# Dense products in halves in a unit's last stage, parts of the norm moved, and the diagonal's product made by GpSimd

## The edit

The strings of words of TensorE, ScalarE and VectorE are reordered: r0 to r3 come a stage later; `down0`/`down1` and `up0`/`up1` are halves of a `down` and an `up`, which stand between the turns of queries and keys and between those of the keys at the end; `root` is cut into `root1` and `root2`; n1, the offset, the spread and p1 are moved. The product of queries and keys for the diagonal is made by GpSimd into a buffer of its own, behind the scan, `near` has two buffers, and VectorE's sum over it comes behind the state. In the routing the bias of each token is made in the dense layer's tail, the wait for the stores of x2 moves from the end of the first block to GpSimd ahead of its first gather, the plan of the steps is made behind the placing masks, and two rounds of 24 matmuls with 32 columns become one round of 24 with 64 columns.

```diff
-PE_PREP = "tot r0 r1 r2 r3 pre q0 q1 q2 q3 k0 k1 k2 k3 tot1"
-PE_SLOT = ("1 w0 up w1 down 2 w2 up w3 down 3 w4 up r0 r1 down 4 w5 up pre r2 r3 down 5 w6 up 6 w7 "
-           "q0 q1 down 7 q2 q3 k0 k1 w8 up k2 k3 keys0 keys1 keys2 keys3 down cross0 cross1 state0 state1 tot out0 out1")
-ACT_PREP = ("squares root offset tot double squares r0 r1 r2 r3 root pre q0 q1 q2 q3 k0 k1 k2 k3 p1 offset "
+PE_PREP = "tot pre r0 r1 r2 r3 q0 q1 q2 q3 k0 k1 k2 k3 tot1"
+PE_SLOT = ("1 w0 up w1 down 2 w2 up w3 down 3 w4 up down 4 w5 up pre r0 r1 down 5 w6 up r2 r3 6 w7 down0 q0 q1 down1 q2 q3 7 "
+           "k0 k1 w8 up0 k2 k3 up1 keys0 keys1 down0 keys2 keys3 down1 cross0 cross1 state0 state1 tot out0 out1")
+ACT_PREP = ("squares root1 root2 offset tot double squares root1 root2 pre r0 r1 r2 r3 q0 q1 q2 q3 k0 k1 k2 k3 p1 offset "
             "tot1")
-ACT_SLOT = ("w0 p2 w1 soft x1 w2 p3 squares w3 soft double w4 p4 soft r0 r1 x3 w5 pre p5 r2 r3 soft "
-            "root w6 b6 spread soft w7 q0 q1 b7 q2 q3 k0 k1 offset w8 k2 k3 x5 p1 keys0 keys1 keys2 keys3 soft "
-            "cross0 cross1 tot y0 y1")
+ACT_SLOT = ("w0 p2 w1 soft x1 w2 p3 w3 soft squares w4 p4 double soft x3 root1 w5 p5 pre r0 r1 soft root2 w6 r2 r3 soft b6 w7 "
+            "q0 q1 q2 q3 b7 k0 k1 spread x5 w8 k2 k3 keys0 keys1 keys2 keys3 p1 soft offset cross0 cross1 tot y0 y1")
 DVE_PREP = "n0 n1 c1 c2 c3 c4 c5 n2 n3 diag scan n0 apply featq featk n1 c1 c2 c3 c4 c5"
-DVE_SLOT = ("1 P1 m1 soft n2 2 P2 m2 soft n3 3 P3 m3 soft n0 4 P4 m4 soft apply "
-            "5 P5 m5 soft featq featk 6 m6 7 m7 soft n1 c1 c2 c3 c4 c5 diag state0 state1")
+DVE_SLOT = ("1 P1 m1 soft n2 2 P2 m2 soft n3 3 P3 m3 soft n0 4 P4 m4 soft apply 5 P5 m5 soft featq featk 6 m6 n1 7 m7 soft "
+            "c1 c2 c3 c4 c5 state0 state1 diag")
...
-        near = sb("near", [P, 2, 2, NR])
+        near = [sb(f"near{i}", [P, 2, 2, NR]) for i in range(2)]
+        same_prod = sb("same_prod", [P, NH * NC * D])
...
-                sp.wait_ge(x2_out, 16 * NT + 16)
...
+            def diagonal(b, u):
+
+                g = b * UB + u
+                flat = "p h c d -> p (h c d)"
+                wait(pool, rows_in, (g + 1) * 128, pool_passed)
+                wait(pool, same_ready, g, pool_passed)
+                nc.gpsimd.tensor_mul(same_prod[:, :], rows[:, 0, :, :, :].rearrange(flat),
+                                     rows[:, 1, :, :, :].rearrange(flat)).then_inc(same_step, 1)
+
             def body(b):
                 for u in range(UB):
                     if not is_last(b, u):
                         scan(pool, nc.gpsimd, pool_passed, *following(b, u))
-
+                        diagonal(*following(b, u))
+
+            diagonal(0, 0)
...
                 act.activation(root[:, :], clamped[:, :], ACT.Sqrt).then_inc(inv_step, 1)
                 act.preload_act_table_set("natural_log_exp_and_others")
+
+            def inverse_of_root(b, u):
+
+                g = b * UB + u
                 act.wait_ge(inv_step, g * 3 + 1)
                 act.activation(root[:, :], root[:, :], ACT.Ln).then_inc(inv_step, 1)
...
-            def down(n, j, par, m):
-
-                pe.wait_ge(g_ready, n + 1 + FREE)
-                if j == 0:
-                    wait(pe, x2_ready, m * 2 + FREE)
-                for f2 in range(2):
+            def down(n, j, par, m, halves=(0, 1)):
+
+                if 0 in halves:
+                    pe.wait_ge(g_ready, n + 1 + FREE)
+                    if j == 0:
+                        wait(pe, x2_ready, m * 2 + FREE)
+                for f2 in halves:
                     for t in range(2):
                         mm = pe.matmul(acc[t][:, 0:DM + NE], gT[:, par, f2 * TP + t * P:f2 * TP + (t + 1) * P],
                                        w_out_sb[:, 2 * j + f2, :], start=(j == 0 and f2 == 0),
                                        stop=(j == FG - 1 and f2 == 1))
-                mm.then_inc(g_used, 1)
-
-            def up(n, j, par, p, arrived):
-
-                if arrived is not None:
-                    pe.wait_ge(weights_in, 48)
-                    pe.wait_ge(y_in, arrived)
-                wait(pe, g_ready, n - 1 + FREE)
-                if isinstance(n, int) and n == 1:
-                    pe.wait_ge(wt_ready, 1)
-                for f2 in range(2):
+                if 1 in halves:
+                    mm.then_inc(g_used, 1)
+
+            def up(n, j, par, p, arrived, halves=(0, 1)):
+
+                if 0 in halves:
+                    if arrived is not None:
+                        pe.wait_ge(weights_in, 48)
+                        pe.wait_ge(y_in, arrived)
+                    wait(pe, g_ready, n - 1 + FREE)
+                    if isinstance(n, int) and n == 1:
+                        pe.wait_ge(wt_ready, 1)
+                for f2 in halves:
                     for kk in range(KD):
                         mm = pe.matmul(ph[par][:, f2 * TP:(f2 + 1) * TP],
                                        w_in_sb[:, kk, (2 * j + f2) * P:(2 * j + f2 + 1) * P],
                                        xT[:, kk, p * TP:(p + 1) * TP], start=(kk == 0), stop=(kk == KD - 1))
-                mm.then_inc(h_done, 1)
+                if 1 in halves:
+                    mm.then_inc(h_done, 1)
...
                 if word == "diag":
-                    dve.wait_ge(rows_in, (g + 1) * 128)
-                    flat = "p h c d -> p (h c d)"
-                    dve.wait_ge(totals_ready, g + turned_totals)
-                    nc.vector.tensor_mul(prod1[:, 0:NH * NC * D], rows[:, 0, :, :, :].rearrange(flat),
-                                         rows[:, 1, :, :, :].rearrange(flat)).then_inc(same_step, 1)
                     dve.wait_ge(same_step, g + 1)
-                    nc.vector.tensor_reduce(same[:, :], prod1[:, 0:NH * NC * D].rearrange("p (n d) -> p n d", d=D), AX,
+                    nc.vector.tensor_reduce(same[:, :], same_prod[:, :].rearrange("p (n d) -> p n d", d=D), AX,
                                             ALU.add).then_inc(same_ready, 1)
                     dve.wait_ge(same_ready, g + 1)
-                    wait(dve, spreaded, g)
-                    nc.vector.tensor_mul(view(near, 0, [[BLK, NH * NC], [1, BLK]]),
+                    wait(dve, spreaded, g - 1)
+                    nc.vector.tensor_mul(view(near[u % 2], 0, [[BLK, NH * NC], [1, BLK]]),
                                          view(near_one, 0, [[0, NH * NC], [1, BLK]]),
...
+            def bias_of_tokens():
...
+                nc.vector.tensor_scalar(flag, kind, 1.0, None, ALU.is_equal).then_inc(bias_step, 1)
...
+                nc.vector.tensor_add(token_bias[:, :], token_bias[:, :], other).then_inc(bias_step, 1)
...
+                    if n == (B - 1) * PB * FG + FG:
+                        bias_of_tokens()
...
+            pool.wait_ge(x2_out, 16 * NT + 16)
...
-            for part in range(2):
-                pe.wait_ge(worth_ready, part + 1)
-                for n in range(NT):
-                    if part == 0 and n % ROWS_AT == 0:
-                        pe.wait_ge(rows_ready, n // ROWS_AT + 1)
-                    mm = pe.matmul(po[part][:, 0:32], at_row[:, n, :], worth[:, part, n, :], start=(n == 0),
-                                   stop=(n == NT - 1))
-                mm.then_inc(placed, 1)
+            pe.wait_ge(worth_ready, 2)
+            for n in range(NT):
+                if n % ROWS_AT == 0:
+                    pe.wait_ge(rows_ready, n // ROWS_AT + 1)
+                mm = pe.matmul(po[0][:, 0:64], at_row[:, n, :], worth[:, n, :, :].rearrange("p o s -> p (o s)"),
+                               start=(n == 0), stop=(n == NT - 1))
+            mm.then_inc(placed, 1)
...
             def up(i, s, x):
 
-                if x == 0:
-                    pe.wait_ge(x_taken, i + 1)
                 place = pe.value_load(which_i[0:1, bass.ds(i, 1)], min_val=0, max_val=RING - 1)
                 if x == 0:
                     need = pe.value_load(loads_i[0:1, bass.ds(i, 1)], min_val=1, max_val=NE)
                     pe.wait_ge(loaded, need)
+                    pe.wait_ge(x_taken, i + 1)
...
-            link(nc.vector.tensor_add(logits[:, :], logits[:, :], t1[:, :]))
+            link(nc.vector.tensor_add(logits[:, :], logits[:, :], token_bias[:, :]))
...
-            link(nc.vector.tensor_scalar(done_i[:, :], tiles_upto[:, :], 1.0, None, ALU.add))
...
-            nc.vector.tensor_copy(which_i[:, :], wrap[:, :]).then_inc(plan_ready, 1)
...
-            nc.vector.tensor_mul(worth[:, 0, :, :], at_tile[:, :, :], view(token, 0, [[1, NT], [0, 32]])
-                                 ).then_inc(worth_ready, 1)
+            nc.vector.tensor_mul(worth[:, :, 0:1, :].rearrange("p n o s -> p n (o s)"), at_tile[:, :, :],
+                                 view(token, 0, [[1, NT], [0, 32]])).then_inc(worth_ready, 1)
+            nc.vector.tensor_mul(worth[:, :, 1:2, :].rearrange("p n o s -> p n (o s)"), at_tile[:, :, :],
```

(86 more changed lines are left out.)

## The program it belongs to

```python
# q, k, v, a_re, a_im: (4, 8, 768, 48), float32
mag = sqrt(a_re**2 + a_im**2)
scale = minimum(mag, 0.999) / (mag + 1e-6)
for t in range(768):
    S = (a_re + 1j * a_im)[t] * scale[t] * S        # per row of the 48 x 48 state
    S_re += outer(k[t], v[t])
    y[t] = q[t] @ S_re
x = y.transpose(0, 2, 1, 3).reshape(3072, 384)
h = x @ w_in                                        # 384 x 2048
x = (maximum(h, 0) + log1p(exp(-abs(h)))) @ w_out   # 2048 x 384
logits = x @ w_gate + modality_bias[modality_id]    # 8 experts
e = argmax(logits)                                  # per token
out = softmax(logits)[e] * (maximum(x @ w1[e], 0) @ w2[e])   # 384 x 1024 x 384
```

## The kernel as it stood

| | before |
| --- | --- |
| time, median of 3 runs | 1486.47 us (1483.46 to 1487.24) |
| the profiled execution's own time | 1488.83 us |
| its span, first to last instruction | 1487.1 us |
| granted TensorE clock, mean | 0.913 of full speed |
| busy: TensorE matmuls | 1257.7 us (85%) |
| busy: VectorE | 867.3 us (58%) |
| busy: ScalarE | 662.7 us (45%) |
| busy: GpSimd | 415.8 us (28%) |
| `up` matmuls, L973, 1152 of them | 287.2 us, 401 ns each |
| `down` matmuls, L958, 768 of them | 271.3 us, 497 ns each |
| feature times decay on VectorE, L1153, 112 of them | 208.0 us, 1857 ns each |

### Profiler output for the unedited kernel

One profiled execution on the slowest core, in us unless ns is written; L12 is line 12 of the kernel. 1 busy time (PEld: TensorE's weight loads), 2 busy tenths in 40 slices (PEclk: granted clock), 3 DMA queues, 4 the chain that ended last, 5 costly groups with the idle time before them and its releaser, 6 DMA issues. The chain is left out here.

```text
span 1487.1 us, 29219 instructions
## 1 busy us (share of the span) xinstructions
PE 1257.7 (85%) x10413; PEld 877.2 (59%) x10414; DVE 867.3 (58%) x1513; ACT 662.7 (45%) x1233; POOL 415.8 (28%) x483
## 2 busy tenths in 40 slices
PE   1247879889889888898898898999769999999997
PEld 0136756656667566566676666777555555555554
DVE  6877887887787777877877875511231222222221
ACT  4364575685775755756757755533200110011000
POOL 2236326336246143262461440000001111111111
PEclk9855568999999999999999999999959999999999
DMA  3602202202203021121131110000158231010000
GB/s 90 208 17 65 49 17 65 49 29 65 56 21 76 18 61 33 36 73 43 34 76 34 33 44 1 21 19 11 63 208 297 100 110 37 25 35 25 24 16 4
DMA packets 124747, 85.09 MB, mean 57 GB/s; under 512 B 86056, under 2 KB 118902, under 8 KB 124240
## 3 DMA queue, kind: packets, MB, share of 16 engines
q1 hardware_dynamic: 120656, 74.00, 17.6%
q0 software_dynamic: 3968, 9.45, 2.0%
HBM read 70.63 MB, written 10.81 MB: 55 GB/s over the span
## 5 line engine op out<-in xcount | busy, mean ns | idle before, releaser
L973 PE MATMUL ph<-xT,w_in_sb 128*128 128x256 f32 x1152 | 287.2, 401 | 0.2 <-DVE gT L1202 0.2
L958 PE MATMUL acc<-w_out_sb,gT 128*128 128x392 f32 x768 | 271.3, 497 | 0.0
L1153 DVE TENSOR_TENSOR feat<-feat,decay 96x1536 f32<-96x1536 f32 x112 | 208.0, 1857 | 107.4 <-PE sc L885 83.7
L973 PEld LDWEIGHTS ph<-xT,w_in_sb 128*128 128x128 f32 x1152 | 224.8, 201 | 37.4 <-issue 0.8
L389 POOL TENSOR_TENSOR scan<-total 128x252 f32<-128x252 f32 (+2 forms) x90 | 89.0, 989 | 529.5 <-ACT total L631 519.6
L1460 ACT ACTIVATE hid<-p 128x512 f32<-128x512 f32 x62 | 37.0, 597 | 354.9 <-PE pht L1512 251.1
L958 PEld LDWEIGHTS acc<-w_out_sb,gT 128*128 128x128 f32 x768 | 143.2, 192 | 84.2 <-issue 2.1
L1502 PE MATMUL p<-ring,xgT 128*128 x372 | 173.6, 604 | 4.6 <-issue 4.6
L1523 PE MATMUL po<-ring,hidT 128*128 x496 | 165.2, 486 | 0.7 <-DVE hidT L1649 0.7
L1523 PEld LDWEIGHTS po<-ring,hidT 128*128 128x128 f32 x496 | 91.9, 190 | 58.9 <-issue 1.4
L390 POOL TENSOR_TENSOR scan<-total 128x252 f32<-128x252 f32 (+2 forms) x90 | 117.2, 1303 | 0.0
(11 more groups left out here) (188 smaller groups left out, 1968.4 us busy)
## 6 DMA issues: line engine op xcount, KB each, us to landing
ring<-in_moe_w SPq DMA_DIRECT2D x16, 1536.0 KB, 12.3
ra<-in_a_re SPq DMA_DIRECT2D x32, 144.0 KB, 2.9
ra<-in_a_im SPq DMA_DIRECT2D x32, 144.0 KB, 3.0
rq<-in_q SPq DMA_DIRECT2D x32, 144.0 KB, 2.9
rk<-in_k SPq DMA_DIRECT2D x32, 144.0 KB, 3.0
rows<-in_q SPq DMA_DIRECT2D x64, 72.0 KB
rows<-in_k SPq DMA_DIRECT2D x64, 72.0 KB
vt<-in_v SPq DMA_DIRECT2D x64, 72.0 KB, 2.3
```

The costliest lines, as they stand in the source:

```text
L958: mm = pe.matmul(acc[t][:, 0:DM + NE], gT[:, par, f2 * TP + t * P:f2 * TP + (t + 1) * P], w_out_sb[:, 2 * j + f2, :], start=(j == 0 and f2 ...
L973: mm = pe.matmul(ph[par][:, f2 * TP:(f2 + 1) * TP], w_in_sb[:, kk, (2 * j + f2) * P:(2 * j + f2 + 1) * P], xT[:, kk, p * TP:(p + 1) * TP], ...
L1153: nc.vector.tensor_mul(both, both, factor).then_inc(updated, 1)
```

## Expected

TensorE's fixed word order was taken to set the units' pace, with only its waits to win: 1486.5 us less 28 in the units and 10 in the routing gave 1448 us, range 1425 to 1474.

## Measured

The kernel now needs 4.3% less time.

| | before | changed |
| --- | --- | --- |
| time, median of 4 runs | 1485.53 us (1483.46 to 1487.24) | 1422.17 us (1420.73 to 1422.64) |
| ratio to the kernel before | 1 | 0.9572, 95% interval 0.9556 to 0.9589 |
| span of the profiled execution | 1487.1 us | 1420.9 us |
| granted TensorE clock, mean | 0.913 | 0.931 |

What follows compares the result with a forecast made beforehand.

Steps and rivals of the forecast that it cites:

- No dense matmul goes away, so only waits can shrink.: Units: TensorE keeps all its dense matmuls, so the gain comes from its waits alone, 28 us after contention.
- Of the other 72 us about a quarter.: Units: of TensorE's waits for feature copies, query features and key copies, 18 us go; the rest partly comes back elsewhere.
- the four waits that I named: TensorE, 60 to 1000 us: feature copies 42.9 us, doubled decay 15.1, query features 15.0, key copies 14.2.
- 5 us for contention: Units: some 5 us taken off the waits won, leaving 28 us.
- The change puts half a `down` or `up` into these places.: Units: halves of dense work fill TensorE's waits for copies and query features; the decay is asked for a stage later.
- I expect the 15 us of the decay to go.: Units: TensorE's wait for the doubled decay, 15.1 us between 60 and 1000 us, disappears.
- The diagonal's product, "worth nearly nothing": Units: taking this product off VectorE saves it 0.76 us per unit, but VectorE then waits for TensorE anyway.
- The way to a slower time: Units: VectorE's 112 level products (1.86 us each) slow by a fifth, some 40 us lost, 1489 us; chance of slower 0.07.
- The routing, 10 us: Routing: 5 us at the first gather's turn; bias 1.4, plan 2.2, store wait 2 leave; a 1 us mask product joins.
- The experts stay as they are.: Experts: no change in time expected.

## Review

### Why the prediction was wrong

I predicted 1448 us (1425 to 1474); measured were 1422.17 us, 3 us below the range. The side was right and the gain was 63 us instead of 38.

**The main cause of the measured outcome.** 52 of the 66 us that the span lost lie in the sixteen units with the last dense groups. There TensorE waited some 27 us less, and because it waited less its clock was reduced for less time, which made the same matmuls 25 us shorter. The largest single wait that went was one for ScalarE. TensorE turns the queries of a unit in two pairs, and the second pair needs ScalarE's copy of the first. In the kernel before that copy started 4.8 us after TensorE had made them (mean of units 5 to 14; units 5 to 15 are the eleven beside which the dense layer runs and another unit follows), because two table loads with the root of the norm, the block copies, the spread (2.12 us) and a softplus stood ahead of it in ScalarE's fixed order. In one unit of the kernel before it reads so (the first pair, the spread, the copy, the second pair):

```profile
615.74 0.85 PE L836 MATMUL pt<-ident,fq 128*96 128x128 f32 x6 [1.26 <-DVE fq L1122]
...
617.39 2.12 ACT L680 ACTIVATE attn<-near 32x384 f32<-32x384 f32 x4
...
621.36 0.98 ACT L651 ACTIVATE feat<-pt 96x384 f32<-96x384 f32 x2
...
621.97 0.96 PE L836 MATMUL pt<-ident,fq 128*96 128x128 f32 x6 [1.89 <-ACT feat L651]
```

This wait came to 20.2 us in units 5 to 15, and ten of the thirteen stretches at 1.2 GHz there began right behind it, between the start of the second pair of query turns and the first key turns. The change moves the square root with its loads ahead of the scan's result, where ScalarE had been idle (4.5 us in the unit looked at), and the spread behind the first key copies; the lag is 0.9 us and the wait 3.2 us. With these two moves undone alone the kernel took 1460.45 us, a ratio of 0.9817 instead of 0.9572, which is 36 of the 63 us, far more than any other part undone alone. TensorE then waited up to 3.9 us in one piece, and its clock over eleven units was 0.92 instead of 0.97.

The 36 us are not what ScalarE's lateness cost in the kernel before. There the same two moves alone (with the block copies behind the softplus) take the wait away altogether and bring 16 us (1473.94 against 1489.36 us). The new order of TensorE needs them more: it puts half a `down` behind the first pair of query turns, where a whole one and level 7 stood, and without the moves the wait is 37.5 us instead of 20.2. So the gain is that of the two orders together, and it can't be split between them.

**"No dense matmul goes away, so only waits can shrink."** This is the step that failed. The waits did shrink by about what I took: over all sixteen units TensorE's idle time fell by some 27 us against 28 predicted. But the matmuls themselves became shorter too. In units 5 to 15 TensorE's busy time fell from 565.6 to 549.6 us on the same matmuls, and in the first four by another 9 us. That is 25 us which the sum did not have, nearly all of what it missed. The cause is the granted clock: TensorE was at 1.2 GHz for 58 us of units 5 to 15 before and for 31 us after, and for 140 and 124 us of the first four; half of the difference, 22 us, is an estimate of what that gives back. That waits bring the low clock on is shown by the kernel before with 16 useless matmuls per unit put into its waits: 1470.74 us against 1484.85, the time at 1.2 GHz down to 3 us, and `up` matmuls of 389 ns instead of 410. The Trainium skill, page "TensorE: Matmul & The Clock Gate", section "Terms", puts the penalty at the throttled time times the share of clock taken away. By that the 55 us less at half clock would be worth an estimated 27 us in that run, and the trace agrees: the work that was there before took 27.7 us less, while the stretch was 21.7 us shorter, as 6 us of the added work did not fit into waits.

**"Of the other 72 us about a quarter."** That the net came out at 27 us was partly luck. Of the four waits that I named, 64 us went where I took 33; and where I took 5 us for contention, the waits for the scan, the mixed features, the crossed copies and the prefix grew by 53 us together.

**"The change puts half a `down` or `up` into these places."** I took the halves for the lever. With the halves alone undone the kernel took 1425.12 us, 3 us more, and the intervals overlap. Alone in the kernel before they bring 21 us. In the changed kernel they move the waits: with them TensorE waits 11 us less for the scan and the query features (in 600 us) and 11.5 us more for the crossed copies.

**"I expect the 15 us of the decay to go."** The wait for the doubled decay did go, but its time came back at the next word. From the level-3 to the level-5 products a unit takes 15.7 us before and 15.9 after (mean of units 5 to 14). TensorE now asks for the scan's result earlier and waits for GpSimd: from the turn of the totals to `pre` it is about 27 us in both kernels, 25 us of which is the scan. That a filled wait comes back in part elsewhere was said; where it came back was not.

**The diagonal's product, "worth nearly nothing".** Right as far as can be seen: with this product of queries and keys put back from GpSimd on VectorE the kernel took 1425.99 us, and the interval overlaps that of the changed kernel.

**The way to a slower time,** VectorE's level products slowed by a fifth by GpSimd's new product and the moved norm. It didn't happen. VectorE's level products took 1882 ns instead of 1857, not a fifth more.

**The routing, 10 us** from one round of placing matmuls instead of two and a shorter chain. It measured 10.6: 5.2 us at the turn behind the first gather (5 predicted), 4.0 us ahead of the gather (4.6 predicted), and 1.4 us behind the turn, where TensorE now reads the ring's place and the count of loads while it would wait anyway.

**"The experts stay as they are."** They gave 4.0 us, all in the first steps: from the first expert matmul to the third group of them took 15.7 us before and 11.6 after. Of this 1.4 us are issue time ahead of the second group (two registers are read earlier), and the rest is clock: TensorE was at 1.2 GHz for 8.4 us of the experts' start before and for 3.0 after, and the first twelve matmuls took 7.90 us before and 6.88 after.

What stays open: how the gain of the units divides. Undone one at a time in the changed kernel the two moves of ScalarE cost 36 us, level 7's place 8, the diagonal 4 and the halves 3 (for the last two the intervals overlap that of the changed kernel); put alone into the kernel before, ScalarE's moves bring 16 us and the halves 21. The norm's first part on VectorE, the later turns r0 to r3 and ScalarE's other moves (the squares, the doubling, the offset) were not run by themselves. Nor is it known why the wait for the mixed features grew by 15 us in units 1 to 4.

### What to carry to other kernels

Look at an in-order engine off the critical one for what stands ahead of the word that the critical engine waits for: here 36 us hung on two moves on an engine that was busy for 45% of the time. Undoing a part in the changed kernel says what the change needs, not what the part would have brought by itself (16 us here); only both runs together tell. Price a wait of TensorE by what it does to the clock as well as by its length, and look for matmuls of one shape whose mean is above that of the same shape elsewhere; they show that price in the page. A wait that is filled moves on to the next producer that is late, so find the loop that carries a fixed time (here the 27 us around GpSimd's scan) before counting a saving ahead of it.

### What the runs showed of the hardware that was not expected

- TensorE's clock fell behind short waits, and 0.95 looks harmless as a mean. In each of units 5 to 14 of the kernel before it fell at the same place, ahead of the first key turns. In the one looked at, three waits of 1.3, 1.9 and 0.9 us stood near each other, with turns, 2.8 us of `down` and 0.9 us of level 7 between the first two; the clock went to 1.2 GHz at 623.6 us, behind the second wait and in the third, and the 12 `up` matmuls that followed took 3.68 us instead of 2.86. With useless matmuls in these waits the same 12 took 2.76 us, and the clock of units 5 to 15 was 1.00.
- GpSimd's products of the scan vary from 0.45 to 2.2 us for 128 to 248 elements a partition. These rows of the kernel before show it:

```profile
583.44 0.61 POOL L389 TENSOR_TENSOR scan<-total 128x248 f32<-128x248 f32 x1 [0.18 <-POOL total L393]
584.01 2.13 POOL L390 TENSOR_TENSOR scan<-total 128x248 f32<-128x248 f32 x1
```

  The Trainium skill, page "SBUF — State Buffer", section "SBUF: two separate sides", says that VectorE and GpSimd share one pair of ports as an exclusive lock for a whole instruction, when VectorE's has two inputs in SBUF (or runs in a 2-port mode). The two rows fit this. The first ran while VectorE was idle for most of its time; VectorE's level product, with two inputs in SBUF, began at 583.85 and ended at 585.67, and the second row, of the same shape and 1.5 us longer, ended 0.5 us behind it. No run here isolates it.
